# Gate logits of the first mixture: from TensorE to multiply-and-sum operations of VectorE

## What was changed

The eight gate columns are laid out on the host as rows, each repeated over 64 partitions (`gates_spread`, 128 x 2048), and loaded into SBUF after the last store of the attention. At the head of a tile VectorE multiplies the row of the tile before by each of the eight and sums along the row. That gives 128 x 8 partial sums, one set for each half of a token; one matmul with two identity blocks adds the halves. The two turns, the copy and the gate matmuls stay only for the last tile. The inverse of the gate's sum moves behind the copy of the turned hidden half, the turn of the next tile's rows moves between the two hidden turns, and in GpSimd's loop the gather is asked for ahead of the copy that waits for the scatter.

```diff
@@ build
+        dots = mpart(E)
+        wide_gates = shared[:, 0:E * HM].rearrange("p (e n) -> p e n", e=E)
+        fold_halves = shared[:, E * HM:E * HM + TS]
+        products = [shared[:, E * HM + TS + i * HM:E * HM + TS + (i + 1) * HM] for i in range(3)]
+        products += [row[1][:, i * HM:(i + 1) * HM] for i in range(2)] + [mpart(HM) for _ in range(3)]
@@ SyncE
             store_tile(NT - 1)
+            sp.dma_start(shared[:, 0:E * HM], gates_spread).then_inc(s.spread_in, 16)
@@ GpSimd
             def scatter1(g):
-                nc.gpsimd.tensor_copy(idx_out[:, :], slot_list[:, bass.ds(g, 1)]).then_inc(s.lists_in, 1)
                 wait_apart(pool, s.lists_in, 2 * g + 3)
...
             def keep_made(g):
...
                 nc.gpsimd.tensor_copy(xs[:, E:E + HM], xp).then_inc(s.xs_made, 1)
+                nc.gpsimd.tensor_copy(idx_out[:, :], slot_list[:, bass.ds(g, 1)]).then_inc(s.lists_in, 1)
...
             with pool.Fori(0, total) as g:
+                gather1(g + 2)
                 keep_made(g)
-                gather1(g + 2)
                 pool.wait_ge(s.row2_made, g + 1)
                 scatter1(g)
@@ TensorE
+            def join_dots():
+                last = mm(lb[0:TS, 0:E], fold_halves, dots, start=True, stop=True, skip_group_check=True)
+                last.then_inc(s.logits2_done, 1)
...
                         turn_h(0)
-                        pe.wait_ge(s.xp_made, CREDIT + g)
-                        pe.wait_ge(s.xpT_made, CREDIT + g)
-                        turn_xp()
+                        pe.wait_ge(s.gathered, 16 * (g + 2))
+                        turn1()
                         pe.wait_ge(s.hidden_made, CREDIT + 2 * g + 2)
                         turn_h(1)
-                        pe.wait_ge(s.gathered, 16 * (g + 2))
-                        turn1()
-                        pe.wait_ge(s.xpT_made, CREDIT + g + 1)
-                        gate_xp()
+                        pe.wait_ge(s.dots_made, CREDIT + g + 1)
+                        join_dots()
                         pe.wait_ge(s.hT0_made, g + 1)
@@ ScalarE
-                act.wait_ge(s.xp_turned, g + 1)
-                act.wait_ge(s.logits2_done, CREDIT + g)
-                a.copy(flat(xpT), bank[7][:, 0:2 * P]).then_inc(s.xpT_made, 1)
                 act.wait_ge(s.h_turned, 2 * g + 2)
@@ VectorE
                 v_.tensor_copy(x_keep, x_next).then_inc(s.gate_chain, 1)
+            def invert_gate(g):
                 dve.wait_ge(s.exp_made, g + 1)
...
+            def dot_gates():
+                for e in range(E):
+                    last = v_.tensor_tensor_reduce(products[e], xp, wide_gates[:, e, :], 1.0, 0.0, ALU.mult, ALU.add,
+                                                   dots[:, e:e + 1])
+                last.then_inc(s.dots_made, 1)
...
             with dve.Fori(0, total) as g:
+                dve.wait_ge(s.xp_made, CREDIT + g)
+                dot_gates()
                 dve.wait_ge(s.h_turned, 2 * g + 1)
                 dve.wait_ge(s.down_done, CREDIT + g)
                 v_.tensor_copy(hT1[:, 0, :, :, :].rearrange("p r j n -> p (r j n)"), bank[1][:, 0:2 * P]
                                ).then_inc(s.hT0_made, 1)
+                invert_gate(g)
                 read_tile(g + 1)
...
-                dve.wait_ge(s.xp_turned, g + 1)
                 dve.wait_ge(s.xs_made, g + 1)
                 v_.scalar_tensor_tensor(out=xp, in0=bank[6][:, 0:HM], scalar=gate, in1=x_keep, op0=ALU.mult,
                                         op1=ALU.add).then_inc(s.xp_made, 1)
                 keep_tile(g + 1)
+            invert_gate(total)
```

More of the change, by code:

```diff
@@ L125, in __init__ @@
         self.xp_turned = sem("xp_turned")
+        self.spread_in = sem("spread_in")
+        self.fold_made = sem("fold_made")
+        self.dots_made = sem("dots_made")
         self.xs_made = sem("xs_made")
@@ L164, in __init__, with build @@
         self.scattered2 = sem("scattered2")
-def build(nc, q_turned, k_turned, v_rows, v_blocked, gates_packed, moe_w1, moe_w2, moe2_w1, moe2_w2, out):
+def build(nc, q_turned, k_turned, v_rows, v_blocked, gates_packed, gates_spread, moe_w1, moe_w2, moe2_w1, moe2_w2, out):
     B = k_turned.shape[0]
@@ L826, in _ @@
             pool.wait_ge(s.scores_in, 16)
-            nc.gpsimd.tensor_copy(idx_out[:, :], slot_list[:, bass.ds(total, 1)]).then_inc(s.lists_in, 1)
             wait_apart(pool, s.lists_in, 2 * total + 2)
@@ L1093, in _ @@
             pe.wait_ge(s.xp_made, CREDIT + bounds[E])
-            pe.wait_ge(s.xpT_made, CREDIT + bounds[E])
             turn_xp()
-            pe.wait_ge(s.xpT_made, CREDIT + bounds[E] + 1)
+            pe.wait_ge(s.xpT_made, 1)
             gate_xp()
@@ L1246, in _ @@
             a = nc.scalar
-            credit(act, s.hidden_made, s.xpT_made, s.hidden2_s, s.y2_s, s.x2T_made)
+            credit(act, s.hidden_made, s.hidden2_s, s.y2_s, s.x2T_made)
             def load_piece(b, i):
@@ L1356, in _ @@
                 gate_exp(g + 1)
-            act.wait_ge(s.xp_turned, total + 1)
-            act.wait_ge(s.logits2_done, CREDIT + total)
+            act.wait_ge(s.xp_turned, 1)
             a.copy(flat(xpT), bank[7][:, 0:2 * P]).then_inc(s.xpT_made, 1)
@@ L1389, in _ @@
             v_ = nc.vector
-            credit(dve, s.xp_made)
+            credit(dve, s.xp_made, s.dots_made)
             def block_max(b, h):
@@ L1657, in _ @@
             link(v_.tensor_scalar(first_keys[:, half:], first_digits[:, half:], -(1 << 31), None, ALU.bitwise_xor))
+            def dot_gates():
[3 more added lines that the diff above has]
+                last.then_inc(s.dots_made, 1)
+            dve.wait_ge(s.spread_in, 16)
+            v_.tensor_tensor(out=fold_halves, in0=ident[:, 0:TS], in1=ident[:, TS:P], op=ALU.add).then_inc(s.fold_made, 1)
+            dve.wait_ge(s.fold_made, 1)
+            dve.wait_ge(s.place_cleared, 3)
             read_tile(0)
@@ L1865, in _ @@
             list_tokens(link, E - 1, (lambda: None, lambda: None))
-_INS = ["q_turned", "k_turned", "v_rows", "v_blocked", "gates_packed", "moe_w1", "moe_w2", "moe2_w1", "moe2_w2"]
+_INS = ["q_turned", "k_turned", "v_rows", "v_blocked", "gates_packed", "gates_spread", "moe_w1", "moe_w2", "moe2_w1", "moe2_w2"]
 def lay_out(q, k, v, moe_w_skip, moe_w_gate, moe2_w_gate, **rest):
@@ L1886, in lay_out @@
                 v_rows=v_rows.reshape(batch, seq + 2 * WINDOW, heads * dim),
+                gates_spread=np.repeat(moe2_w_gate.reshape(2, -1, moe2_w_gate.shape[1]).transpose(0, 2, 1).reshape(2, -1),
+                                       half, axis=0),
                 gates_packed=gates.reshape(-1, 2 * dim, wide).transpose(1, 0, 2).reshape(2 * dim, -1))
```

## What the kernel has to compute

```python
def _moe_ref(x, w_skip, w_gate, w1, w2):          # first mixture
    do_compute = x @ w_skip > 0
    xc = x[do_compute]
    logits = xc @ w_gate
    e_idx = np.argmax(logits, axis=1)
    gate_w = softmax(logits)[np.arange(len(xc)), e_idx]
    for e in range(E):                            # E = 8, D = 512, F = 1024
        mask = e_idx == e
        h = np.maximum(xc[mask] @ w1[e], 0.0)
        y[mask] = gate_w[mask, None] * (h @ w2[e])
    out[do_compute] = xc + y

def _moe2_ref(x, w_gate, w1, w2):                 # second mixture
    logits = x @ w_gate                           # the logits that the change is about
    # tokens go to experts in the order of their logits, 384 to each expert
    ...
```

## Where the time went without the edit

| | us |
|---|---|
| median of 3 executions (lowest, highest) | 739.42 (737.41, 741.22) |
| the profiled execution, its own time | 741.5 |
| its span in the trace | 739.7 |
| TensorE matmul busy | 672.6 (91%) |
| VectorE busy | 360.3 (49%) |
| ScalarE busy | 183.3 (25%) |
| GpSimd busy | 201.6 (27%) |

### Its profile

One profiled execution on the slowest core, in us unless ns is written; L12 is line 12 of the kernel. 1 busy time (PEld: TensorE's weight loads), 2 busy tenths in 40 slices (PEclk: granted clock), 3 DMA queues, 4 the chain that ended last, 5 costly groups with the idle time before them and its releaser, 6 DMA issues.

```text
span 739.7 us, 15439 instructions
## 1 busy us (share of the span) xinstructions
PE 672.6 (91%) x5262; PEld 465.8 (63%) x5262; DVE 360.3 (49%) x1523; ACT 183.3 (25%) x639; POOL 201.6 (27%) x279
## 2 busy tenths in 40 slices
PE   1999998978999999824999999999999999999994
PEld 1689897966899988723654645555555455454551
DVE  4698898883222222378464473663726637200000
ACT  0667776721111222100111102111111011111110
POOL 4587688412233333311002021020110200321001
PEclk9999999998999999955799999999999999999998
DMA  9969995794935297104343070250620704470000
GB/s 271 257 220 275 275 287 180 254 312 137 380 128 196 96 404 313 16 2 151 123 167 134 15 287 28 89 211 14 232 84 3 285 28 155 148 286 24 19 15 28
DMA packets 64220, 120.76 MB, mean 163 GB/s; under 512 B 8548, under 2 KB 22860, under 8 KB 64168
## 3 DMA queue, kind: packets, MB, share of 16 engines
q1 hardware_dynamic: 51512, 88.24, 35.2%
q10 hardware_dynamic: 7104, 15.50, 6.7%
q0 software_dynamic: 5552, 16.31, 6.1%
HBM read 105.75 MB, written 15.75 MB: 164 GB/s over the span
## 4 chain that ended last, share of the span: by engine, by line
PE 75%; DVE 8%; DMA 7%; issue 4%; POOL 2%; ACT 1%; POOLq 0%; SPq 0%; DVEq 0%; ACTq 0%
PE bank L1197 23%; PE bank L1212 23%; PE bank L904 5%; PE bank L1056 4%; PE bank L1041 4%; PE bank L1126 3%; PE bank L928 3%; DMA rows<-mix,idx_out 3%; DMA mix<-rows,idx_in 3%; PE bank L914 2%; PE bank L1159 2%; DMA scratch<-in_k_turned 1%; DVE scratch L1398 1%; PE bank L939 1%; PE bank L952 1%
## 5 line engine op out<-in xcount | busy, mean ns | idle before, releaser
L1197 PE MATMUL bank<-scratch,weights 128*128 128x384 f32 x512 | 176.6, 499 | 0.1
L1212 PE MATMUL bank<-weights,scratch 128*128 128x512 f32 x384 | 175.2, 600 | 0.0
L1197 PEld LDWEIGHTS bank<-scratch,weights 128*128 128x128 f32 x512 | 94.4, 192 | 62.4 <-issue 9.4
L1212 PEld LDWEIGHTS bank<-weights,scratch 128*128 128x128 f32 x384 | 69.6, 190 | 70.7 <-issue 68.4
L904 PE MATMUL bank<-scratch 128*128 128x120 f32 x384 | 58.3, 299 | 15.9 <-POOL scratch L687 15.5
L1371 ACT ACTIVATE scratch<-bank 128x384 f32<-128x384 f32 x64 | 31.4, 490 | 152.4 <-PE bank L1197 152.4
L855 POOL DMA_INDIRECT out<-scratch,idx x24 | 24.6, 1025 | 148.5 <-ACT scratch L1377 146.6
L1264 ACT ACTIVATE scratch<-shared,neg_max 128x120 f32<-128x120 f32 x144 | 55.1, 383 | 40.3 <-DVE neg_max L1409 29.7
L904 PEld LDWEIGHTS bank<-scratch 128*128 128x128 f32 x384 | 51.9, 207 | 17.6 <-issue 16.3
L1377 ACT COPY scratch<-bank 128x512 f32<-128x512 f32 x24 | 14.1, 586 | 151.2 <-PE bank L1212 151.2
L1041 PE MATMUL bank<-weights,mix 128*64 128x256 f32 x416 | 48.1, 379 | 2.1 <-DVE mix L1647 2.1
(11 more groups left out here) (260 smaller groups left out, 904.1 us busy)
## 6 DMA issues: line engine op xcount, KB each, us to landing
weights<-in_moe_w SPq DMA_DIRECT2D x20, 2048.0 KB, 8.2
scratch<-in_moe_w SPq DMA_DIRECT2D x8, 2048.0 KB, 17.8
mix<-in_v_rows SPq DMA_DIRECT2D x48, 192.0 KB
weights<-in_moe_w ACTq DMA_DIRECT2D x16, 512.0 KB, 6.2
scratch<-in_q_turned SPq DMA_DIRECT2D x48, 128.0 KB, 4.8
scratch<-in_k_turned SPq DMA_DIRECT2D x14, 400.0 KB, 7.8
weights<-in_v_blocked ACTq DMA_DIRECT2D x24, 192.0 KB, 5.1
rows<-row SPq DMA_DIRECT2D x12, 272.0 KB, 3.8
```

Source lines behind the costliest of these rows:

```text
L1197: last = mm(hb2[f % 2][:, 0:CAP], w1_sb[odd][:, c, f * P:(f + 1) * P], xT2[odd][:, c, :], start=(c == 0), stop=(c == C - 1), skip_group_ch ...
L1212: last = mm(yb2[c % 2][:, :], hT2[odd][:, f, c * P:(c + 1) * P], w2_sb[odd][:, f, :], start=(f == 0), stop=(f == FC - 1), skip_group_check ...
```

## Measured

The kernel now needs 0.61% less time.

| | before | after |
|---|---|---|
| median of 16 executions each (lowest, highest), us | 741.12 (737.41, 742.37) | 736.36 (733.19, 738.54) |
| ratio, 95% interval | | 0.9939 [0.9924, 0.9954] |
| span of the profiled execution, us | 739.7 | 735.3 |
| TensorE matmul busy, us | 672.6 | 660.8 |
| VectorE busy, us | 360.3 | 403.0 |

The change makes the kernel faster by 0.61%, 4.5 us (interval 3.4 to 5.6 us). VectorE is busy for 43 us more and TensorE for 12 us less; neither number is the gain.

What follows compares the result with a forecast made beforehand. TensorE was taken to bound the first mixture; 6.5 us from fifteen tiles plus 1 for late tiles less 1.5 for the last scatter gave 6 us, less a little VectorE loop overhead: 734.0 us, range 730.0 to 740.0.

Steps and rivals of the forecast that it cites:

- That TensorE bounds the tile: First mixture: TensorE's 15 tiles follow one another without a gap, 122.4 us in all, 8.74 us each.
- The start of the second projection: First mixture tile: without gate work it waits for VectorE's copy, starting about 0.45 us sooner; fifteen tiles save 6.5 us.
- The price of the operations: VectorE's eight multiply-and-sum operations per tile: 0.345 us each for 256 elements, 2.76 us for eight, ending just in time.
- The prediction's way to a slower kernel: Operations cost 0.45 us each, VectorE's copy comes 0.9 us late, tile grows 0.4 us, kernel 746 us; slower 0.13.
- The earlier gather "should also remove the late tiles, about 1 us": First mixture loop: asking for the gather earlier removes the late tiles, a gain of about 1 us.
- The longer end: End of first mixture: last scatter issued behind a gather that waits for the exponent, some 1.5 us later.
- The load of 1 MB: At the start: an added load of 1 MB, which should hide behind the lists.

## Afterwards

### Why the prediction was right, and which terms were not

The main cause of the gain is TensorE's shorter tile of the first mixture, 8.10 us instead of 8.67 us where no gather of rows is late. It becomes time only because GpSimd also asks for the next gather ahead of its wait for the last scatter. With the logits on VectorE and GpSimd's old order the kernel took 742.47 us against 741.41 us (ratio 1.0018 [0.9995, 1.0040]); with the new order alone 740.16 us (0.9990 [0.9966, 1.0013]); with both the ratio is 0.9939 [0.9924, 0.9954]. Neither part alone gives a difference that can be told from none. In the traces the loop of 14 tiles took 123.36 us before, 123.32 us with the logits on VectorE alone, 121.33 us with the order alone and 118.66 us with both. Of the 4.7 us the order brings 2.0 us by itself; the shorter tile adds 2.7 us to that, and nothing without it.

The new order of TensorE and VectorE inside a tile (the turn of the next rows between the hidden turns, the inverse of the gate's sum behind the copy) came together with the removed gate work. No run has one without the other, so the 0.57 us of the tile are not divided between them.

**That TensorE bounds the tile** was right. With half of the multiply-and-sum operations left out, VectorE had 1.3 us to spare and the tile stayed at 8.10 us.

**The start of the second projection.** The prediction said that with the gate work gone this start waits for VectorE's copy of the turned hidden half, and comes 0.45 us sooner. It came 0.55 us sooner (0.97 us after the first hidden turn instead of 1.52 us), 0.06 us behind the end of that copy. The step put the copy at the old distance of 0.56 us from the turn; in the new order it starts after 0.48 us. The whole tile is 0.57 us shorter. Over the 14 tiles of the loop this saves 14 x 0.57 = 8.0 us, and the last tile adds 0.57 us: 8.6 us where the prediction had 6.5 us (fifteen times its own 0.45 us are 6.75 us).

**The price of the operations** was right almost to the digit: forecast 0.345 us from one to the next, worked out from a shorter operation of the same kind in the attention; measured 0.35 us, and 421 ns for one. The Trainium skill, "VectorE: DVE Perf Modes", section "The TRN2 errata", gives (N + 151) / 0.96 ns for an fp32 addition of two tensors; for 256 elements that is an estimate of 424 ns, and the multiply-and-sum of this trace agrees within 1%. The prediction's way to a slower kernel, 0.45 us for each operation and so a tile that waits for VectorE, did not come about.

**The earlier gather "should also remove the late tiles, about 1 us"**: this step failed. Late gathers cost 2.0 us of the loop before and 5.3 us after, a loss of 3.3 us in place of a gain of 1 us. The prediction added the two parts as if each kept its worth. In the old tile of 8.67 us the new order alone removes all late gathers (14 equal tiles). The tile of 8.10 us leaves a gather 0.57 us less, the turn that needs its rows stands 0.56 us earlier in the tile (no run puts it back), and the gather still has to wait for the exponent of the tile before, which ScalarE reads from the buffer that the gather fills. Where weights are landing that is not enough: with the reloads of weights left out the later tiles were all 8.10 us and the loss fell to 3.3 us, all of it while the first weights still landed. With the old order in the short tile the loss was 9.9 us, because the gather then waits behind the scatter's landing as well (5.82 us in one tile). So the order is worth 9.9 - 5.3 = 4.6 us in the short tile and 2.0 us in the long one. The Trainium skill, "DMA: Bandwidth & Descriptors", section "Queues, rings and completion order", says that each DMA engine takes turns between the queues that have work, a packet at a time. The traces agree with it as far as they go (three late tiles in 40 us at 273 GB/s, none at 27 GB/s without the reloads), but no run shows the turns themselves.

**The longer end**, from the start of the last residual update to the addition that completes the scores of the second mixture, was forecast 1.5 us longer and was 2.1 us longer (5.73 to 7.85 us). The reason given, a scatter issued behind a gather that waits for the exponent, was only partly right. The last scatter is issued 1.1 us later against the last update, and it takes 0.87 us longer from issue to the reading of the scores; the reading itself takes 0.15 us more. With the gather order alone the end grew by only 0.44 us; with the logits on VectorE and the old order it was 8.31 us, 2.6 us longer. Most of it comes with the logits on VectorE and not with the gather order; why the scatter takes 0.87 us longer stays open.

**The load of 1 MB** of spread gate weights cost nothing that shows: the operation that waits for it ran at 172.32 us, ahead of the first gathered rows at 173.06 us.

The sum by the traces is 8.6 us less 3.3 us less 2.1 us, 3.2 us; the prediction's sum was 6 us, and its time 5.4 us below the 739.42 us that it started from. The measured 4.5 us (3.4 to 5.6 us) lies between. The profiled execution after was also 1.0 us ahead when TensorE turned the first tile's rows (172.98 us against 173.95 us), before the changed loop begins, so two single traces don't settle the last microsecond. That the total came out near the forecast is partly luck, errors that cancel: the tile gave 2.1 us more than forecast, and late gathers (4.3 us) and the end (0.6 us) took that and more.

### What to carry to other kernels

When the tile of the engine that bounds a loop gets shorter, work out the period of every other loop around it again, transfers above all: here the chain scatter, copy, gather just about fitted the old tile (it cost 2.0 us of 123 us) and took back the whole gain until its order was changed. Two changes of which neither shows a gain alone can be worth something together, so test them together as well. The price of an operation in a new shape is best taken from the same operation in the trace, with its spacing rather than its duration: 0.35 us against 0.42 us here, 0.6 us over eight.

### What the runs showed of the hardware

Four kernels of this study have the logits on VectorE: the changed one, the one with GpSimd's old order, the one without the reloads of weights and the one with four of the eight operations. In these the last scatter took 3.15 to 3.88 us from issue to the reading of the scores; in the two with the logits on TensorE, the kernel before and the one with the new order alone, it took 2.28 us. The DMA share by queue shows one difference there, here for 303 to 306.5 us of the kernel after (packets, MB, share):

```profile
q0 software_dynamic: 48, 0.06, 5.8%
q8 instruction: 1, 0.02, 1.8%
```

The same stretch of the kernel before (308 to 311 us) has the first queue alone:

```profile
q0 software_dynamic: 48, 0.06, 5.6%
```

One block of instructions is fetched just then in each of the four, and in neither of the other two. That the fetch delays the scatter's last packet fits these six traces; no run moved the fetch, so it stays open.
